# Two-layer MoE kernel: x's sums read from PSUM, POOL's low parts as stages of their own, down groups in twin order, second x spread over two steps

## The edit

The three matrices of sums and the DVE's low parts of x read `turn_x`'s two PSUM banks instead of the copy `x_raw`, where they can; the scratch banks are released by the DVE's last reader instead of ScalarE's copies. The third sum is formed from `two[2:4] - one[0:2]` and no longer waits for the second. Low parts are stages (`lo_x`) of their own, so that the plan places them; the raw low parts of the last pair of the first layer move from POOL to DVE. Down groups take tiles in the order 3, 0, 4, 1, 5, 2 instead of 3, 4, 5, 0, 1, 2, and a pair's turning in the second layer is queued after its two tiles, not after the fifth tile of the step for all three pairs; one piece is taken at each spot, not two. Where `split_dn` and `split_up` fall into one step, the down weights come first. The rest of attention's stages begins with the ones left over, and its first tail takes three.

```diff
-    TILES = tuple(range(HALF, QT)) + tuple(range(HALF))
+    TILES = tuple(t for i in range(HALF) for t in (HALF + i, i))
...
-        pieces = [(("turn_x", *pair),), (("sum_x", *pair), ("hi_x", *pair, 0)), (("hi_x", *pair, 1),)]
-        if not layer:
-            pieces[2:2] = [(("logits", b, i),)]
-            pieces.append((("turn_logits", b, i),))
-        return pieces
+        if layer:
+            return [(("turn_x", *pair),), (("sum_x", *pair), ("hi_x", *pair, 0)),
+                    (("lo_x", *pair, 0), ("hi_x", *pair, 1), ("lo_x", *pair, 1))]
+        return [(("turn_x", *pair),), (("sum_x", *pair), ("hi_x", *pair, 0)), (("lo_x", *pair, 0), ("logits", b, i)),
+                (("hi_x", *pair, 1), ("turn_logits", b, i)), (("lo_x", *pair, 1),)]
...
-        return order, pending + later + ends
+        return order, later + pending + ends
...
+            for w in range(2, NW):
+                if n == last_step[w - 2] + 2:
+                    work += [("split_dn", w, j) for j in range(2)] + [("load_dn", w + 1)]
             for w in range(1, NW):
                 if n == (last_step[w - 2] + 1 if w > 1 else 1):
                     work += [("split_up", w, j) for j in range(4)] + [("load_up", w + 1)]
-            for w in range(1, NW):
-                if n == (last_step[w - 2] + 2 if w > 1 else 1):
-                    work += [("split_dn", w, j) for j in range(2)] + [("load_dn", w + 1)]
+            if n == 1:
+                work += [("split_dn", 1, j) for j in range(2)] + [("load_dn", 2)]
...
             def tile(t):
                 if n > 1:
                     plan.append(("D", n - 1, t))
+                if n and steps[n - 1][0:2] == (NE - 1, FQ - 1) and t % 2:
+                    second.extend(turned_x(1, steps[n - 1][2], t // 2))
...
             def spot(main):
-                for _ in range(2 if len(second) > 5 else 1):
-                    if second:
-                        plan.extend(second.pop(0))
-                if main and n and pieces:
+                if second:
+                    plan.extend(second.pop(0))
+                elif main and n and pieces:
                     plan.extend(pieces.pop(0))
...
-            tail(2)
+            tail(3)
...
-            if n and steps[n - 1][0:2] == (NE - 1, FQ - 1):
-                for i in range(HALF):
-                    second += turned_x(1, steps[n - 1][2], i)
...
+    def raw_by_dve(layer, b, i):
+
+        return layer == 1 or (b, i) == (B - 1, HALF - 1)
+
+    def xr_n(layer, b, i):
+
+        return x_n(layer, b, i) - (NPAIR - 1 if raw_by_dve(layer, b, i) else 0)
...
             if what in ("turn_x", "turn_x2"):
-                return act_x, X_ACT * (x_n(*stage[1:]) - 1) + (1 if what == "turn_x" else 2)
+                if raw_by_dve(*stage[1:]):
+                    return dve_xr, 2 * xr_n(*stage[1:])
+                return dve_sum, X_SUM * x_n(*stage[1:])
...
-                one, two = x_raw[:, 0, :, :], x_raw[:, 1, :, :]
+                one, two = blocks(scratch["turn_x", layer, b, i]), blocks(scratch["turn_x2", layer, b, i])
                 if pair:
                     e.wait_ge(pool_xl, 2 * pair)
                 e.wait_ge(act_x, X_ACT * pair + 2)
-                raw.tensor_tensor(x_sum[:, 0, :, :], two[:, 0:2, :], one[:, 0:2, :], ALU.subtract).then_inc(dve_sum, 1)
+                raw.tensor_tensor(x_sum[:, 0, :, :], two[:, 0:2, :], x_raw[:, 0, 0:2, :], ALU.subtract).then_inc(dve_sum, 1)
+                raw.tensor_tensor(x_sum[:, 2, :, :], two[:, 2:4, :], x_raw[:, 1, 0:2, :], ALU.subtract).then_inc(dve_sum, 1)
                 e.wait_ge(dve_sum, s0 + 1)
                 raw.tensor_tensor(x_sum[:, 1, :, :], two[:, 2:4, :], x_sum[:, 0, :, :], ALU.subtract).then_inc(dve_sum, 1)
-                e.wait_ge(dve_sum, s0 + 2)
-                raw.tensor_tensor(x_sum[:, 2, :, :], x_sum[:, 1, :, :], one[:, 0:2, :], ALU.subtract).then_inc(dve_sum, 1)
+                e.wait_ge(dve_sum, s0 + 3)
                 raw.tensor_tensor(x_sum[:, 3, :, :], one[:, 2:4, :], x_sum[:, 1, :, :], ALU.subtract).then_inc(dve_sum, 1)
...
-                raw.tensor_tensor(x_lo[b][:, 0:2, :, cut].rearrange("p a c t -> p (a c) t"), x_raw[:, 0, :, :],
+                raw.tensor_tensor(x_lo[b][:, 0:2, :, cut].rearrange("p a c t -> p (a c) t"), one,
...
-                raw.tensor_tensor(x_lo[b][:, 2, :, cut], x_raw[:, 1, 2:4, :], x_hi[b][:, 2, :, cut].bitcast(F32),
+                raw.tensor_tensor(x_lo[b][:, 2, :, cut], two[:, 2:4, :], x_hi[b][:, 2, :, cut].bitcast(F32),
...
-                elif what == "hi_x" and n[0] == 0 and n[3] == 0:
+                elif what == "lo_x" and n[3] == 0 and not raw_by_dve(*n[0:3]):
...
-                elif what == "hi_x" and n[3] == 1:
+                elif what == "lo_x" and n[3] == 1:
```

More of the change, by code:

```diff
@@ L683, in product @@
                     e.wait_ge(pool_xl, 2 * x_n(int(x >= NE), b, HALF - 1))
[L684 to L687, removed]
+                    for i in range(HALF):
+                        pair = (int(x >= NE), b, i)
+                        e.wait_ge(dve_xr if raw_by_dve(*pair) else pool_xr, 2 * xr_n(*pair))
                     if n >= 2:
@@ L835, in turn_x @@
                     e.wait_ge(pe_lg, min(pair, NPAIR))
-                    e.wait_ge(pool_xr, 2 * min(pair, NPAIR))
-                if pair > NPAIR:
-                    e.wait_ge(dve_xr, 2 * (pair - NPAIR))
+                    e.wait_ge(pool_xr, 2 * min(pair, NPAIR - 1))
+                if pair >= NPAIR:
+                    e.wait_ge(dve_xr, 2 * (pair - NPAIR + 1))
                 for s, name in enumerate(("turn_x", "turn_x2")):
@@ L1052, in sum_x, with lo_x @@
                 e.wait_ge(act_x, X_ACT * pair + 2)
-                raw.tensor_tensor(x_sum[:, 0, :, :], two[:, 0:2, :], one[:, 0:2, :], ALU.subtract).then_inc(dve_sum, 1)
+                raw.tensor_tensor(x_sum[:, 0, :, :], two[:, 0:2, :], x_raw[:, 0, 0:2, :], ALU.subtract).then_inc(dve_sum, 1)
+                raw.tensor_tensor(x_sum[:, 2, :, :], two[:, 2:4, :], x_raw[:, 1, 0:2, :], ALU.subtract).then_inc(dve_sum, 1)
                 e.wait_ge(dve_sum, s0 + 1)
                 raw.tensor_tensor(x_sum[:, 1, :, :], two[:, 2:4, :], x_sum[:, 0, :, :], ALU.subtract).then_inc(dve_sum, 1)
-                e.wait_ge(dve_sum, s0 + 2)
-                raw.tensor_tensor(x_sum[:, 2, :, :], x_sum[:, 1, :, :], one[:, 0:2, :], ALU.subtract).then_inc(dve_sum, 1)
+                e.wait_ge(dve_sum, s0 + 3)
                 raw.tensor_tensor(x_sum[:, 3, :, :], one[:, 2:4, :], x_sum[:, 1, :, :], ALU.subtract).then_inc(dve_sum, 1)
-            def lo_x(b, i):
-                a0, cut = X_ACT * (x_n(1, b, i) - 1), slice(i * P, (i + 1) * P)
+            def lo_x(layer, b, i):
+                a0, cut = X_ACT * (x_n(layer, b, i) - 1), slice(i * P, (i + 1) * P)
+                one, two = blocks(scratch["turn_x", layer, b, i]), blocks(scratch["turn_x2", layer, b, i])
                 e.wait_ge(act_x, a0 + 3)
-                raw.tensor_tensor(x_lo[b][:, 0:2, :, cut].rearrange("p a c t -> p (a c) t"), x_raw[:, 0, :, :],
+                raw.tensor_tensor(x_lo[b][:, 0:2, :, cut].rearrange("p a c t -> p (a c) t"), one,
                                   x_hi[b][:, 0:2, :, cut].rearrange("p a c t -> p (a c) t").bitcast(F32),
@@ L1181, in dve @@
                     sum_x(*n)
-                elif what == "hi_x" and n[0] == 1 and n[3] == 0:
-                    lo_x(*n[1:3])
+                elif what == "lo_x" and n[3] == 0 and raw_by_dve(*n[0:3]):
+                    lo_x(*n[0:3])
                 elif what == "logits":
```

## The computation

```python
def reference(q, k, v, ...):
    # sliding-window attention with sinks; B=2, H=8, S=768, D=64
    a = softmax(where(keep, scale * q @ k.T, -1e9))
    x = (a @ v).transpose(0, 2, 1, 3).reshape(1536, 512)

    # 8 dense experts, gates by 8 Sinkhorn rounds
    P = exp(x @ w_gate - max)                       # 1536 x 8
    for _ in range(8):
        P /= P.sum(1, keepdims=True) + 1e-9
        P /= P.sum(0, keepdims=True) + 1e-9
        P *= N / E
    out = sum(P[:, e:e+1] * (relu(x @ w1[e]) @ w2[e]) for e in range(8))   # F = 1024

    # second layer: squared ReLU, F = 2048
    return relu(out @ w_in) ** 2 @ w_out
```

## The kernel as it stood

| | |
|---|---|
| median of 3 executions | 1474.6 us (1470.01 to 1477.24) |
| profiled execution, its time and its span | 1470.64 us, 1468.8 us |
| PE (TensorE) busy | 1417.6 us, 97% |
| DVE (VectorE) busy | 791.9 us, 54% |
| ACT (ScalarE) busy | 521.4 us, 36% |
| POOL (GpSimd) busy | 497.2 us, 34% |
| chain that ended last | PE 89%; DVE 3%; ACT 3%; issue 2%; POOL 2% |
| mean granted clock of TensorE | 0.986 of full speed |
| one low part of up weights by POOL (128x512) | 1297 ns |
| hid_lo by DVE (L1084), hid_hi by ACT (L906) | 571 ns, 525 ns |

### Its profile

One profiled execution on the slowest core, in us unless ns is written; L12 is line 12 of the kernel. 1 busy time (PEld: TensorE's weight loads), 2 busy tenths in 40 slices (PEclk: granted clock), 3 DMA queues, 4 the chain that ended last, 5 costly groups with the idle time before them and its releaser, 6 DMA issues.

```text
span 1468.8 us, 19393 instructions
## 1 busy us (share of the span) xinstructions
PE 1417.6 (97%) x7279; PEld 1246.5 (85%) x7279; DVE 791.9 (54%) x1523; ACT 521.4 (36%) x1160; POOL 497.2 (34%) x491
## 2 busy tenths in 40 slices
PE   6989989999999999999999999999999978999999
PEld 4767779889889888888898898888898867888887
DVE  6556336554554554554555555545545665566655
ACT  4565343233333323333233333333332433433331
POOL 3442253373323323324223324233233333433210
PEclk9999899999999999999999999999999998999999
DMA  5332010101100101101111001001001000011002
GB/s 123 82 67 51 1 44 29 44 29 29 44 29 29 44 29 36 37 29 36 37 29 44 29 29 43 30 29 44 29 29 44 15 25 19 29 45 42 29 1 86
DMA packets 72595, 55.92 MB, mean 38 GB/s; under 512 B 40240, under 2 KB 60720, under 8 KB 72496
## 3 DMA queue, kind: packets, MB, share of 16 engines
q1 hardware_dynamic: 72496, 54.62, 12.6%
HBM read 51.46 MB, written 3.15 MB: 37 GB/s over the span
## 4 chain that ended last, share of the span: by engine, by line
PE 89%; DVE 3%; ACT 3%; issue 2%; POOL 2%; DMA 0%; DVEq 0%; ACTq 0%; POOLq 0%
PE bank L730 44%; PE bank L709 39%; PE bank L638 3%; PE bank L611 1%; ACT prob L931 1%; POOL x_lo L1345 1%; PE bank L586 1%; PE bank L620 1%; PE bank L646 1%; DVE part L1092 0%; DVE acc L1111 0%; ACT x_hi L850 0%; DVE part L1076 0%; ACT x_raw L840 0%; DVE prob L1168 0%
## 5 line engine op out<-in xcount | busy, mean ns | idle before, releaser
L1108 DVE SCALAR_TENSOR_TENSOR acc<-bank,gate,acc 128x512 f32<-128x512 f32 x336 | 252.2, 751 | 378.6 <-PE bank L730 378.6
L709 PE MATMUL bank<-x_hi,up_hi 128*128 128x384 f32 x1120 | 380.3, 340 | 13.0 <-POOL x_lo L1345 6.5
L730 PE MATMUL bank<-dn_hi,hid_hi 128*128 128x512 f32 x960 | 375.0, 391 | 9.8 <-POOL dn_lo L1355 7.3
L730 PE MATMUL bank<-dn_hi,hid_lo 128*128 128x512 f32 x960 | 381.7, 398 | 0.0
L730 PE MATMUL bank<-dn_lo,hid_hi 128*128 128x512 f32 x960 | 379.8, 396 | 0.0
L709 PE MATMUL bank<-x_lo,up_hi 128*128 128x384 f32 x1120 | 379.6, 339 | 0.0
L709 PE MATMUL bank<-x_hi,up_lo 128*128 128x384 f32 x1120 | 376.8, 336 | 0.0
L709 PEld LDWEIGHTS bank<-x_hi,up_hi 128*128 128x128 f32 x1120 | 212.5, 190 | 38.5 <-ACT part L891 8.2
L906 ACT ACTIVATE hid_hi<-part 128x384 fp32r<-128x384 f32 x192 | 100.9, 525 | 390.1 <-DVE part L1076 390.1
L709 PEld LDWEIGHTS bank<-x_lo,up_hi 128*128 128x128 f32 x1120 | 212.5, 190 | 21.0
L730 PEld LDWEIGHTS bank<-dn_hi,hid_lo 128*128 128x128 f32 x960 | 180.3, 188 | 38.5
(11 more groups left out here) (118 smaller groups left out, 1145.2 us busy)
## 6 DMA issues: line engine op xcount, KB each, us to landing
up_raw<-in_moe_w SPq DMA_DIRECT2D x32, 512.0 KB, 3.4
dn_raw<-in_moe_w SPq DMA_DIRECT2D x32, 512.0 KB, 3.5
up_raw<-in_moe_w_in SPq DMA_DIRECT2D x8, 512.0 KB, 3.6
dn_raw<-in_moe_w_out SPq DMA_DIRECT2D x8, 512.0 KB, 3.5
q_raw<-in_q SPq DMA_DIRECT2D x12, 256.0 KB, 3.8
k_raw<-in_k SPq DMA_DIRECT2D x12, 256.0 KB, 3.1
v_t<-in_v SPq DMA_DIRECT2D x12, 256.0 KB, 3.3
out<-acc SPq DMA_DIRECT2D x12, 256.0 KB, 2.0
```

Of the source, the lines that this page charges most:

```text
L709: i = raw.matmul(dst[:, 0:N], w[:, a, c, :], moving[:, m, c, :], start=(first and c == 0 and p == 0), stop=(c == 1 and p == 2), skip_group ...
L730: ins = raw.matmul(bank[D_BANKS[d % 2]][:, :], hid[:, 2 * j + half, cut], w[:, j, :], start=(j == 0 and p == 0), stop=(j == 1 and p == 2))
L1108: raw.scalar_tensor_tensor(acc[:, T, :], src, gate[:, T, x:x + 1], acc[:, T, :], ALU.mult, ALU.add).then_inc(dve_y, 1)
```

## Measured

Faster: a run takes 1.3% less time than it did.

| | before | changed |
|---|---|---|
| median | 1472.3 us (4 runs) | 1453.22 us (4 runs, 1453.15 to 1456.0) |
| ratio | | 0.9872, 95% interval 0.9838 to 0.9907 |
| span of the profiled execution | 1468.8 us | 1451.5 us |
| TensorE busy | 1417.6 us | 1407.2 us |
| TensorE idle (span less busy) | 51.2 us | 44.3 us |

The change is 19 us faster by the medians, 17.3 us between the two traces. TensorE runs the same 7279 matmuls in both, so the 10.4 us that its busy time shrank is put down to the clock; only 6.9 us are idle time.

What follows compares the result with a forecast made beforehand. TensorE was taken to bound the kernel; -7.5 idle, -3 clock, -2 end of attention, +1.5 closing step gave -11 us, less 1 us for scatter: about 1464.5 us, range 1457 to 1473.

Steps and rivals of the forecast that it cites:

- the clock: Around the second layer's x, two stretches at clocks 0.86 and 0.83 lose about 3 us each; half, 3 us, won.
- scatter: Closing term of the sum: -11 us, less 1 us for scatter in how the clock answers.
- idle terms: About 7.5 us won around the second layer's x, 2 at the end of attention; 1.5 lost in the closing step.
- The end of attention: DVE takes 1.42 + 0.69 us off POOL's chain ahead of the first products; the 3.2 us wait shrinks by 2 us.
- The second x: In the 80 us around it TensorE stands still 15.6 us; 8 us of idle left, about 7.5 us won.
- The waits that the forecast named as left over: Last pair still split shortly before use, about 2 us per batch; up split last in step (8,0,0), about 3 us.
- TensorE's turning: Strongest other side: scratch-bank and up split waits give back the down load's saving; about 1474 us; no separate chance given.
- The order of the weight splits: Down split first at the end of a step should remove the 5.5 us wait for POOL's dn_lo.
- The twin order of down groups in the closing step: Last hidden block needed one down group after the last product instead of three: costs about 1.5 us.

Runs made afterwards that it cites:

- the second layer's part alone: Changed kernel with attention and the first layer's x as before; twin order, early spread turning, second-layer PSUM reads, down split first kept: 1469.85 us, ratio 0.997 to before.
- the first layer's part alone: Changed kernel with the second layer's turning, tile order and weight split order as before; attention's and first layer's changes kept: 1462.37 us, ratio 0.9947 to before.

## Review

### Why the direction was right and the size wrong

The forecast was 1464.5 us, at least 1457; the kernel took 1453.2. The step that failed is the clock. The forecast gave it 3 us, from two stretches around the second layer's x, less 1 us for scatter; it measured 10.4 us, the busy time that the same matmuls lost. Of these, 8.7 us lie in attention and the first three expert steps, where the forecast had no term for it. Its idle terms, 7.5 and 2 us won and 1.5 us lost, add up to 8 us against 6.9 measured. That this is near is partly luck, since the 6.9 us are made of other pieces. By place, 9.6 of the 17.3 us between the traces lie ahead of the fourth expert step, where the forecast had 2, and 7.7 around the second layer's x and behind it, where it had 9.

**The main cause, which the forecast gave no term: where GpSimd computes the low parts of x during attention.** In the kernel before, GpSimd computed the low parts of x (1.33 to 1.42 and 0.72 us, or two of 1.26 us) ahead of a copy of 0.24 us that packs the probabilities of the sinks. TensorE stood still for that copy five times, 5.8 us in all. A sixth such wait, of 1.8 us, comes before any low part of x and is in every trace; the six together, 7.6 us, are the longest total in the list of waits. With the low parts as stages of their own, one or two pieces later, only the sixth is left. This alone (with the order of attention's left-over stages that goes with it), put into the kernel before, made it 1459.6 against 1477.3 us (ratio 0.9884, 0.9835 to 0.9934). It shortened the stretch from the sixth tile of attention to its end from 95.0 to 85.5 us, with 6.4 us less idle time and 3.4 us at 1.2 GHz where there had been 11.7. With the low parts computed at once again and all else as changed, the kernel was 8 us slower, 1461.2 against 1453.2 us, and 5.7 us between the traces.

In the changed kernel the saved idle time does not show in that stretch, 9.3 us before and 9.1 after: TensorE now waits 5.4 us for banks that DVE's sums hold. What the stretch gained there is the clock, from 11.7 us at 1.2 GHz to none, and 4.6 us of time. How firmly the clock hangs on the low parts' place is open. Two traces with the old place and sums from the copy have 11.7 us there; the new place has 3.4 and 3.7 us with sums from the copy and none in three traces with sums from PSUM; the old place with sums from PSUM has 3.8 us.

**The clock was looked for only near the second x.** Before, it fell to 1.2 GHz three times in attention for 3.4 us each, once across its end for 10.2 us, and once for 6.8 us in the first expert's first steps (mean granted clock 0.72 from 190 to 200 us), which followed the wait of 3.2 us for x_lo. After, one drop of 3.4 us was left of all these. By the clock records TensorE was busy at 1.2 GHz for 35.1 us before and 10.1 us after. Half of the difference, 12.5 us, is a little more than the 10.4; in attention, too, such stretches cost less than half of their length, 7.4 us for one of 17.1. The Trainium skill, "TensorE: Matmul & The Clock Gate", section "What's actually happening", says that a clock gate passes a share of the pulses of the array's clock, set by how busy TensorE has been of late, half of them in its low state. The traces agree on the half, as every drop is recorded at 0.5 of full speed. They do not show what brought a drop on: idle time between the sixth tile and the end of attention was nearly equal, 9.3 and 9.1 us, with and without drops.

**The end of attention.** Moving the last pair's raw low part (1.42 + 0.69 us) from GpSimd to DVE was expected to win 2 us. The wait of 3.2 us there is gone, but pauses of about 1 us each took its place, and steps 0 to 2 fell from 5.3 to 4.4 us idle. They still became 4.1 us shorter, 60.0 to 55.9, mostly since the time at 1.2 GHz fell from 11.1 to 3.4 us. With the low parts as stages and the last pair left on GpSimd, they took 56.2 us; the move to DVE is worth no more than 0.3 us between these traces, and the clock makes even that uncertain.

**The second x.** Here 7.5 us of idle time and 3 us of clock were expected from the steps around it. The 80 steps are numbered from 0, and 62 to 67 lie around the second x, with (8,1,0) as step 65. They shrank by 5.9 us: 4.1 of idle, 1.1 of clock (8.9 to 6.7 us at 1.2 GHz, halved) and 0.7 that the traces do not divide. The waits that the forecast named as left over are there: 3.4 us for up_lo ahead of step (8,1,0), where it had said 3, and 3.7 us for x_lo, where it had said about 2 for each batch. What it gave no price is TensorE's turning, 2.5 us behind DVE's last read of the scratch banks, which it had named as a risk. The part is sound as a whole: the changed kernel without it took 1462.4 us, 9 us more. From step 62 on it saves 6 us of idle time, 21.5 to 15.5 us there and 21.5 to 15.4 us when put alone into the kernel before.

**The order of the weight splits was credited with 5.5 us that it does not bring.** The forecast took the wait of 5.5 us for dn_lo in step (8,1,0) to come from a down load that starts late. With the up split first again the kernel took 1452.7 us against 1453.2, and that wait did not return. In the trace of the kernel before, that load had been issued at 1133 us, 76 us before the wait ended at 1209.3 us. The second half of the down weights was waiting in the queues: ScalarE took it at 1206.8 us, right behind its work on the second x, and GpSimd at 1208.0 us, right behind 2.5 us of low parts of x for which it had itself waited 6.9 us. It is the same pattern as in attention. The rest of the second layer's part removed it, most likely the turning that begins at the second tile and takes one piece at a spot; this was not run by itself. The order does take 2.6 us out of the steps from 68 on, which the forecast did not list, and the steps around 65 are 2.6 us longer with it.

**The twin order of down groups in the closing step** was charged with 1.5 us. The last step with what follows it took 28.6 us instead of 27.8, 0.8 us more; TensorE's waits for hid_lo there went from 0.2 to 0.8 us. Elsewhere no cost shows: steps 3 to 61 took 924.2 us before and after.

**Reads from PSUM in the first layer bring no time by themselves.** With the first layer's sums back on the copy in SBUF the kernel took 1453.8 us, within 0.6 us of the changed one. In attention it was even shorter from the sixth tile on, 85.6 against 90.4 us, since TensorE no longer waited 5.4 us for banks that DVE's sums held. But in the profiled execution the first five tiles took 5.3 us more, with 13.7 us at 1.2 GHz, and the two cancelled. Why that drop comes in some executions and not in others stays open. Kernels with and without it run the same instructions ahead of it and have the same pause of 1.8 us shortly before.

What also stays open: with only the second layer's part, the kernel was 1469.9 us against 1471.1 (ratio 0.997, 0.9941 to 0.9999), though its trace shows 6.9 us less in the steps concerned. Its profiled execution lost 11.9 us of clock in the first five tiles of attention, more than any gain of this part; whether the others lost as much can't be seen.

### What to carry to other kernels

When TensorE waits for a short instruction of a side engine, look at what stands ahead of it in that engine's queue, and move what nobody needs soon behind it: here 2 to 2.5 us of low parts ahead of a 0.24 us copy cost 5.8 us of waits in five goes, and the same order of work held up the down weights for 5.5 us. Split a change's gain into idle and busy time of the bottleneck engine before naming a cause, and compare the traces between equal pieces of work, not between equal times. Read the list of waits of the whole span before pricing a change by the stretch it seems to be about.

### What the hardware showed that was not expected

- Drops to 1.2 GHz came although pauses were short. In the kernel before, no pause after the first score matmul of attention was longer than 2.4 us up to attention's end, and 11.7 us of busy time fell to that level from the sixth tile on, with 9.3 us idle; in the changed kernel none, with nearly the same 9.1 us idle. The sum of idle time did not decide it, and no rule for their place was found.
- Around the fifth tile of attention the same instructions met 3.4 us at 1.2 GHz in the kernel before and 17.1 us with the second layer's part alone, and 0 us in the changed kernel and 17.1 us with the first layer's part alone; the longest cost 7.4 us. Kernels must be compared by several executions, and stretch by stretch.
- DVE's first sum took 422 ns at the median and up to 1506 ns with both inputs in SBUF; with one input in PSUM all twelve took 411 to 426 ns. What held up the long ones was not looked into:

```profile
L1053 DVE TENSOR_TENSOR x_sum<-x_raw x12: 414/422/1506, 66.6 to 1222.2; 128x256 f32<-128x256 f32 x12
...
L1062 DVE TENSOR_TENSOR x_sum<-bank,x_raw x12: 411/420/426, 65.7 to 1208.7; 128x256 f32<-128x256 f32 x12
```
